# Attention and two expert layers on one core: q and k kept whole on chip, the weight preparation cut up and spread

### Which function is being tuned?

```python
qn = q / (norm(q, axis=tokens) + 1e-6)
kn = k / (norm(k, axis=tokens) + 1e-6)
s = kn.T @ qn / tau                  # 256 x 256
a = softmax(s, -1)
x = v @ a                            # 6016 x 256
h = x @ w_in1                        # 6016 x 2048
y = (h * clip(h + 3, 0, 6) / 6) @ w_out1
h = max(y @ w_in2, 0)
out = (h * h) @ w_out2
```

### What was edited?

**q and k whole.** All 14 loads have places of their own; SP waits for none of them. v's first block is issued after load 8 instead of after load 13; w_in1's four DMAs wait until load 8 has been multiplied, w_out1's until all scores are there. The four pieces of `turn_v` move in among the additions of squares, after numbers 17 to 20. ACT makes the first two w_in1 hi parts ahead of the norm's square root.

**First step.** The four combinations of the first block and the last three of its seven `lo` go from DVE to POOL. The first quarter of the fold is no longer copied out and combined from `wr`: ACT and DVE work on it from PSUM, scaled on the way. The last quarter of the fold moves into group 0: half after the product S1, half after S3. The tokens' slots are numbered anew, so that each product of a step's first group waits only for its own slot.

**Asides.** On ACT both places now stand between ramp c11 and ramp c12. On DVE place 0 stands after both gates and `gated_lo` c21, place 2 between the gates of c11 and c12. No place has more than one instruction of 512 columns, except the combinations of w_in1. y is copied half by ACT, half by DVE. The turning for output is spread over the gates.

**Weights.** Layer 1: hi and lo of w_out1 are made on POOL, 256 columns at a time, lo of w_in1 in pieces of 512 and 384 columns; v's second block is loaded when half of w_in1's lo is done. Layer 2: w_in2 comes in eighths into two places `wu`, and POOL combines 128 columns at a time; ACT makes its hi in groups 5 of step 5 to 4 of step 6, one per group; w_out2's hi and lo are both POOL's.

```diff
-    split_loads = [c for c in range(4, len(loads) - 4, 2)]
+    split_loads = [4, 6, 8]
+    V_AFTER = 8
+TURN_AT = (17, 18, 19, 20)
...
             for c, (t, n) in enumerate(loads):
-                slot = c % QK_SLOTS
-                if c >= QK_SLOTS:
...
+                sp.dma_start(qk[c][:, 0], q_tiles[:, t:t + n, :]).then_inc(qk_loaded[c], 16)
+                sp.dma_start(qk[c][:, 1], k_tiles[:, t:t + n, :]).then_inc(qk_loaded[c], 16)
+                if c == V_AFTER:
+                    load_v(0)
             sp.dma_start(tau_sb[:, :], tau.to_broadcast([P, 1])).then_inc(tau_loaded, 16)
-            load_v(0)
+            sp.wait_ge(scored, max(order.index(c) + 1 for c in split_loads))
             for g in range(QUARTERS):
                 sp.dma_start(w_in1_raw[:, g], w_in1_rows[g]).then_inc(w_in1_loaded[g], 16)
...
-            sp.wait_ge(wi_lo_ready, GROUPS)
+            sp.wait_ge(wi_lo_ready, 8)
             load_v(1)
...
+            def split_wo1(at_):
+                f = wo1_order[at_]
+                pool.wait_ge(w_out1_loaded, 16)
+                pool.wait_ge(fold_made, KC * (f // QUARTERS + 1))
+                nc.gpsimd.tensor_copy(wo_hi[:, f, :], w_out1_raw[:, f, :]).then_inc(wo_hi_ready, 1)
+                pool.wait_ge(wo_hi_ready, at_ + 1)
+                nc.gpsimd.tensor_tensor(wo_lo[:, f, :], w_out1_raw[:, f, :], wo_hi[:, f, :].bitcast(F32),
+                                        ALU.subtract).then_inc(wo_lo_ready, 1)
...
+            for u in range(GROUPS):
+                for at_ in (2 * u, 2 * u + 1):
+                    split_wo2(at_)
+                wi_low(wu[u % 2], GROUPS + u, GROUPS - 2 + u + 1)
+                if u + 2 < GROUPS:
+                    combine_w2(u + 2)
...
                 elif i == 0 and s == 1:
-                    act.wait_ge(wo_lo_ready, GROUPS)
+                    act.wait_ge(wo_lo_ready, NF)
...
             for G in range(STEPS * GROUPS):
+                s = G // GROUPS
+                last = G % GROUPS == 0 and s > PAIRS
                 if G > 0:
                     gate(C21, G - 1)
-                aside(G, 0)
-                if G > 0:
                     gate(C22, G - 1)
                     split_gated(C21, G - 1)
+                aside(G, 0)
                 seed_u4(G)
...
                 gate(C11, G)
+                aside(G, 2)
                 gate(C12, G)
                 split_gated(C11, G)
                 split_gated(C12, G)
-                aside(G, 2)
```

More of the change, by code:

```diff
@@ L157, in build @@
         tau_loaded = sem("tau_loaded")
-        qk_loaded = [sem(f"qk_loaded{s}") for s in range(QK_SLOTS)]
+        qk_loaded = [sem(f"qk_loaded{c}") for c in range(len(loads))]
         v_loaded = sem("v_loaded")
@@ L161, in build @@
         w_out1_loaded = sem("w_out1_loaded")
-        wr_loaded = sem("wr_loaded")
+        wu_loaded = [sem(f"wu_loaded{i}") for i in range(2)]
         wo_raw_loaded = sem("wo_raw_loaded")
@@ L215, in build @@
         contracted = [sem(f"contracted_{n}") for n in TILE]
-        y_staged = sem("y_staged")
+        y_staged = [sem(f"y_staged_c{m}") for m in range(KC)]
         out_turned = sem("out_turned")
@@ L381, in _ @@
+            combine_w2(0)
+            combine_w2(1)
+            for u in range(GROUPS):
+                for at_ in (2 * u, 2 * u + 1):
+                    split_wo2(at_)
+                wi_low(wu[u % 2], GROUPS + u, GROUPS - 2 + u + 1)
+                if u + 2 < GROUPS:
+                    combine_w2(u + 2)
         @block.tensor
@@ L500, in group @@
                     contract(C21, 1, G - 1)
+                else:
+                    fold(QUARTERS - 1, 1)
+                inputs(B22)
                 product(bank_c, S4, B22, G, False).then_inc(hid_made[C12], 1)
+                inputs(T4)
                 pe.wait_ge(h22_ready, G + 1)
@@ L565, in _ @@
                 .then_inc(att_T_hi_ready, 1)
-            split_w_in1(3)
-            for i in range(COMBOS):
+            for i in range(2, COMBOS):
                 split_x(0, i)
+            halves = [fold_bank[0][m].rearrange("p (h f) -> p h f", h=2) for m in range(KC)]
+            act.wait_ge(inv_sum_ready, KC + 1)
+            act.wait_ge(fold_made, 1)
+            nc.scalar.activation(wr[0][:, 0, :], halves[0][:, 0, :], ACT.Copy, scale=inv_sum[:, 0:1]).then_inc(a21_kept, 1)
+            nc.scalar.activation(wi_hi[:, 0, A11, :], halves[0][:, 1, :], ACT.Copy,
+                                 scale=inv_sum[:, 0:1]).then_inc(w0_hi_ready, 1)
@@ L686, in _ @@
                 make_ramp(C11, G)
-                aside(G, True)
+                for late in range(2):
+                    aside(G, late)
                 make_ramp(C12, G)
@@ L868, in aside @@
                 s, g = divmod(G, GROUPS)
[L869 to L889 removed]
+                k = 3 * g + place
```

461 lines of the change are left out of this document (238 added, 223 removed).

### What did one profiled run look like?

How to read it: one execution, slowest core, us unless ns; L and a number is a source line. 1 busy time by engine, 2 the same in 40 slices (tenths; PEclk the granted TensorE clock), 3 DMA queues, 4 the chain that set the end, 5 groups by cost and what they waited for, 6 DMA issues and landing times.

```text
span 1088.6 us, 13394 instructions
## 1 busy us (share of the span) xinstructions
PE 1047.4 (96%) x4624; PEld 862.6 (79%) x4624; DVE 787.3 (72%) x1204; ACT 675.5 (62%) x1146; POOL 92.9 (9%) x62
## 2 busy tenths in 40 slices
PE   8978899999999999999988999999999999999997
PEld 7856677788788788788876788788788788788896
DVE  5997677767777876777756776876876876776665
ACT  6756466666666666666756665665665565566553
POOL 3335100000000000100244100000000000000000
PEclk9989999999999999999999999999999999999999
DMA  9900302001101101010121100003003002100101
GB/s 351 295 1 1 71 8 62 17 1 53 25 1 45 29 1 39 30 39 25 38 85 40 53 10 30 1 1 78 1 1 78 1 1 73 39 1 1 39 1 34
DMA packets 65571, 46.21 MB, mean 42 GB/s; under 512 B 50912, under 2 KB 56544, under 8 KB 65504
## 3 DMA queue, kind: packets, MB, share of 16 engines
q1 hardware_dynamic: 65504, 45.36, 14.1%
HBM read 33.03 MB, written 12.32 MB: 42 GB/s over the span
## 4 chain that ended last, share of the span: by engine, by line
PE 79%; DVE 7%; issue 4%; ACT 4%; POOL 2%; DMA 2%; SPq 1%; DVEq 0%; ACTq 0%; POOLq 0%
PE acc L466 13%; PE acc L470 13%; PE acc L467 13%; PE bank_bc L443 8%; PE bank_bc L445 7%; PE bank_bc L444 7%; PE bank_a L443 3%; PE acc L413 3%; PE bank_a L444 3%; PE bank_a L445 3%; ACT gated_hi L648 2%; PE bank_e L444 1%; PE bank_e L443 1%; PE bank_e L445 1%; DVE xs_lo L742 1%
## 5 line engine op out<-in xcount | busy, mean ns | idle before, releaser
L848 DVE TENSOR_TENSOR gated_lo<-gated,gated_hi 128x512 fp32r<-128x512 f32 (+1 forms) x384 | 264.2, 689 | 110.8 <-ACT gated_hi L648 109.5
L466 PE MATMUL acc<-gated_hi,wo_lo 128*128 128x512 f32 (+1 forms) x768 | 298.0, 388 | 6.6 <-ACT gated_hi L648 3.6
L470 PE MATMUL acc<-gated_lo,wo_hi 128*128 128x512 f32 (+1 forms) x768 | 297.3, 387 | 0.9 <-DVE gated_lo L848 0.9
L467 PE MATMUL acc<-gated_hi,wo_hi 128*128 128x512 f32 (+1 forms) x768 | 296.9, 387 | 0.0
L648 ACT ACTIVATE gated_hi<-gated 128x512 fp32r<-128x512 f32 (+1 forms) x384 | 236.3, 616 | 30.6 <-PE acc L470 29.9
L466 PEld LDWEIGHTS acc<-gated_hi,wo_lo 128*128 128x128 f32 x768 | 144.9, 189 | 37.3 <-issue 5.2
L443 PE MATMUL bank_bc<-xs_hi,wi_hi 128*128 128x512 f32 (+1 forms) x384 | 154.7, 403 | 18.6 <-DVE h L865 9.5
L470 PEld LDWEIGHTS acc<-gated_lo,wo_hi 128*128 128x128 f32 x768 | 144.8, 189 | 30.4 <-DVE gated_lo L848 3.3
L467 PEld LDWEIGHTS acc<-gated_hi,wo_hi 128*128 128x128 f32 x768 | 145.0, 189 | 26.9
L445 PE MATMUL bank_bc<-xs_hi,wi_lo 128*128 128x512 f32 (+1 forms) x384 | 148.8, 387 | 0.0
L444 PE MATMUL bank_bc<-xs_lo,wi_hi 128*128 128x512 f32 (+1 forms) x384 | 148.7, 387 | 0.0
(11 more groups left out here) (124 smaller groups left out, 1291.4 us busy)
## 6 DMA issues: line engine op xcount, KB each, us to landing
qk<-q_dram SPq DMA_DIRECT2D x10, 512.0 KB, 11.2
qk<-k_dram SPq DMA_DIRECT2D x10, 512.0 KB, 12.9
v_raw<-v_dram SPq DMA_DIRECT2D x40, 128.0 KB, 3.3
y_dram<-y_sb SPq DMA_DIRECT2D x10, 512.0 KB, 2.6
xr<-y_dram SPq DMA_DIRECT2D x10, 512.0 KB, 4.7
out_dram<-out_sb SPq DMA_DIRECT2D x40, 128.0 KB, 2.7
w_in_raw<-w_in_dram SPq DMA_DIRECT2D x4, 512.0 KB, 6.8
w_out_raw<-w_out_dram SPq DMA_DIRECT2D x1, 2048.0 KB, 14.1
```

The source lines that it names most:

```text
L466: nc.tensor.matmul(to, wo_lo[:, f, cols], gated_hi[:, tile, 0:n], start=(upper and g == 0), stop=False)
L467: nc.tensor.matmul(to, wo_hi[:, f, cols], gated_hi[:, tile, 0:n], start=False, stop=False)
L470: mm = nc.tensor.matmul(to, wo_hi[:, f, cols], gated_lo[:, tile, 0:n], start=False, stop=(not upper and g == GROUPS - 1))
L848: nc.vector.tensor_tensor(gated_lo[:, tile, 0:n], gated[:, tile, 0:n], gated_hi[:, tile, 0:n].bitcast(F32), ALU.subtract) \
```

### How fast was the old version?

| what | value |
|---|---|
| time, median of 3 runs | 1093.16 us (1091.33 to 1093.49) |
| the profiled execution's own time | 1090.39 us |
| its span, first to last instruction | 1088.6 us |
| PE busy | 1047.4 us, 96% |
| DVE, ACT, POOL busy | 787.3, 675.5, 92.9 us |
| mean granted clock of PE | 0.991 |

### What was expected?

PE's matmuls set the floor; only its idle time above that, waiting for other engines and DMAs, can be won. Terms 1.0 + 14.0 + 11.2 + 9.2 = 35.4 us off 1093.2 give 1057.8, stated as 1057; 8-in-10 range 1046 to 1078.

### What happened to the run time?

Run time went down by 3.2%.

The changed kernel takes 1057.72 us (median, 1056.08 to 1058.27), the kernel before 1092.35 beside it; the ratio is 0.968, 95% interval 0.9663 to 0.9697. Its profiled execution has 1058.27 us and a span of 1056.5, against 1090.39 and 1088.6. So the forecast of 1057 was right as a time; 32.1 us of span were won, where the sum had 35.4. One of its four terms had the wrong sign. The profiled executions say less than the medians, which lie 34.6 us apart: the kernel before's is faster than all its timed runs (from 1091.33), the changed kernel's is the slowest of its four.

The account below looks back on a forecast made before the run.

Parts of the forecast that it names:

- a first mark beyond 73: Sign against the prediction: step 0's first product mark later than 73 us, where 69.9 was predicted.
- Front: Term for the stretch up to the first mark: mark at 69.9 instead of 70.85, 1 us won.
- the scores are scaled at about 54.7: Step at the front: sums over partitions wait for the additions, so scores are scaled at 54.7 instead of 50.43.
- the predicted 9.9 us of the fold: Step at the front: 36 fold matmuls instead of 48 follow the attention's lo, 9.9 us instead of 12.7.
- the front's, 12%: Rival: first quarter's pieces, or v at more than 7.8 us, end later than the fold; 6 us more, 1063; 12%.
- the 28.4 of the prediction: Step at the front: load 9's k lands at the latest at 28.4 us, before v is put ahead of it.
- Step 0: Term for step 0: 86.1 us instead of 100.14, 14 us won; 17 without any waits, 8 if groups 0 to 2 stay.
- the term that I had at 5: Part of step 0: v lands by 88, before its first turning in group 3, so a 5 us wait goes.
- Steps 5 and 6: Term for these steps: ACT no longer waits for combinations; 4.5 of 15.7 us lost are left, 11.2 won.
- The size of the pieces: Claim for POOL's work beside DVE: small pieces shorten each of DVE's waits, but more POOL work makes more of them.
- Ordinary steps: Term for steps 1 to 4 and 7 to 11: moved asides make seed earlier; 9.2 us won, 2 of 11.2 left.
- the slower rival: Rival: the CAST on POOL is dear; at 2.9 us each the 35 us are eaten, at 3 it is 1097; 4%.

Follow-up runs that it names:

- The run with late v: The changed kernel with v's second block loaded only when all of w_in1's lo is done, as before: 1066.05 us, ratio 0.9741.
- the other run: The changed kernel with the last fold quarter (12 matmuls) whole, ahead of group 0's first product: 1063.64 us, ratio 0.9708.

### Why was the prediction right, and where it was not?

The number was hit closer than the working deserves. By the profiled executions the terms missed by +4.9 (front), +0.6, -0.4 and -1.9 us, together 3.3; that the median came within 1 us of the forecast is luck, since the two profiled executions lie at opposite ends of their kernels' runs. The prediction had named a first mark beyond 73 as a sign against itself, and this sign came.

**Front.** Predicted 69.9, measured 74.79; here the working failed, and at one step. Up to the norm it held: load 9 was there at 35.4 (34.4), PE waited 3.78 us for it (2.6), and the additions ended at 48.9 (49.1); behind it the fold took 9.9 us from the attention's lo, as predicted. The failing step is "the scores are scaled at about 54.7": I moved the whole chain of the norm behind the later additions, with no working of its own for the 54.7 and without reading what the changed program had put around it. The diff said that ACT makes two hi parts of w_in1 ahead of the root, and that their DMAs now wait for load 8; this I named in the change and never priced. It costs 2.2 us on ACT and 2.1 through POOL's lo (2.32 against 0.22): 4.3 of the 4.6 us by which the scores are late, and with the root first they are scaled at 55.00. The 1.9 us of lower clock are no further miss: the predicted 9.9 us of the fold held 1.8 for it. In the words of the rivals it is the front's, 12%, but not by its mechanism: the first quarter's pieces did not set the mark, and v cost less than the 7.8 us that it names.

v's own price was nearly right, by another way than I had it. Load 9 landed 7.0 us behind the 28.4 of the prediction, where I had put 6, but not only because v's bytes stood ahead of it. SP's timeline in the changed kernel:

```profile
12.17 16.74 SPq L251 DMA_DIRECT2D v_raw<-v_dram  x8
28.96 0.62 SPq L279 DMA_DIRECT2D qk<-q_dram  x1
```

Issuing v's eight DMAs kept SP until 28.91, so that load 9 was issued at 28.96, where in the kernel before its second half was issued at 13.20.

**Was v amid worth it?** The front, with v in its place, was to win 1 us. By itself that place is worth about nothing (74.63 with v last, 74.79 with v amid), since POOL's combinations need v early, or else push w_in1's lo beside DVE's lo of tokens. v last, together with the root first and another order on POOL and ACT, was part of a kernel that is faster; how much of that is v's, no run shows alone.

**Step 0.** 86.76 against 86.1; group 3 without its wait (11.32 for 10.4), group 0 11.12 for 11.1, group 1 13.11 for 12.2. The run with late v gave 7.3 us for the term that I had at 5; the fold's last quarter, which I had given as wholly hidden in group 0, costs 1.0 of its 2.4 us there, and its place in group 0 spares group 1 the 3.9 us of the other run. Group 2 took 10.20 for 10.9. So the sum is right partly because its errors cancel. w_out1 was done at 115.4 instead of 107, 4.9 of it from the front: nobody waited for it.

**Steps 5 and 6.** 4.1 us are left where I left 4.5. ACT's wait for combinations, 12.7 us before, is 0.9; POOL's for the DMA of w_in2 is 20.5 us in six waits, 3.4 each (3.5 predicted), and hidden. The size of the pieces, which I had named beside it, did nothing here: with whole ones the two steps take 0.3 us more, less than they scatter. DVE's new places, which I had counted for the ordinary steps alone, are worth some 2.5 us here too: with the old ones steps 5 and 6 take 76.3 and 84.8. For the other 9 us that leaves the distance between a unit and its use, though no run shows it by itself.

**Ordinary steps.** 11.1 instead of 9.2: at the floor, where I had left 2 us. That DVE's places matter was right, but they are only about half of the term; ACT's, which the prediction counted with them, gave 0.4 us by themselves.

**Prices.** The profile's groups by form, POOL:

```profile
L364 POOL TENSOR_TENSOR wo_lo<-w_out_raw,wo_hi 128x256 fp32r<-128x256 f32 x16 | 13.7, 853 | 1.3
L372 POOL TENSOR_TENSOR wi_lo<-wu,wi_hi 128x512 fp32r<-128x512 f32 x8 | 11.3, 1407 | 21.5 <-ACT wi_hi L653 21.5
L362 POOL CAST wo_hi<-w_out_raw 128x256 fp32r<-128x256 f32 x16 | 10.7, 667 | 0.0
L391 POOL TENSOR_TENSOR wu<-wu 128x128 f32<-128x128 f32 x8 | 5.5, 682 | 0.0
```

The CAST, the unknown on which the slower rival hung, costs 0.67 us on average and 0.40 alone, below my 0.74. Subtractions of 256 and 512 columns took 0.85 and 1.41 on average for predicted 0.74 and 1.3, combinations of 128 columns 0.54 to 0.68 for 0.45. The mean of 256 columns mixes rows of 0.72 to 0.80 with longer ones; the longest, 1.61 from 72.18, began beside a subtraction of DVE with two SBUF operands that ended at 73.20.

### What carries over to other kernels?

When a chain is delayed by a change, don't shift it as a block: list what the new order puts ahead of each of its links on every engine, with the landing time of the DMA each one waits for. An earlier first mark is worth only what the next stage doesn't give back; where two engines are already busy through its first groups, count their work up to the end of these instead. And a wait constant or a place in a queue that frees a load earlier (7.3 us) can be worth more than reshaping instructions (pieces of 512 or 256 columns: nothing clear of the scatter).

### What did the runs show of the hardware?

- DVE's instructions with a single SBUF tensor were held up by POOL too. The norm's steps on 256 and on 2 columns took 0.64 and 2.32 us beside POOL's lo of w_in1, and 0.29 and 0.22 without it. The reciprocal took 1.75 us beside such a lo (57.48) and with POOL idle (v last, 49.48), and a turning 0.70 us in both surroundings. In the prediction I had counted only operations with two operands in SBUF. The Trainium skill says in "SBUF — State Buffer", section "SBUF: two separate sides", that the shared port pair is also taken by DVE operations in a two-port performance mode, and it counts `tensor_scalar` among those that can enter one. The norm's two steps are such operations, and that they wait agrees with it; whether they ran in that mode, no trace shows.
- An instruction on two columns waited nearly as long as POOL's on 1024 takes (2.36 us): the price was the rest of POOL's instruction, 2.1 us here.
- After 5.0 us of idle PE the granted clock had a stretch of 6.8 us at its lower level, and the turning and the fold took 1.9 us longer than at 1.00; after 2.02 us the stretch was half as long; after 0.72 us the clock stayed at 1.00.
- v's eight DMAs of 128 KB, in runs of 256 bytes, took SP 16.74 us to issue amid the loads of q and k, and 6.35 us when v's second block was issued by itself (85.73). From 26 to 30 us the core's DMA engines moved 137 and 149 GB/s with v amid, 397 and 410 GB/s with v last.
